# A fused attention and mixture-of-experts kernel: a narrower bias built ahead of the embeddings' scaling, another order of the vector engine's work in attention, and the first expert's tokens looked up ahead of the others

## The chip, the cores and the metric

One core of one Trainium2 chip runs the whole program. The metric is the device time of one execution in microseconds (us), as the median of three runs. The engines are PE (TensorE), DVE (VectorE), ACT (ScalarE), POOL (GpSimd) and SP (SyncE, which here only issues DMAs).

## The reference

```python
# attention: q, k, v are (2, 8, 768, 64)
scores = scale * np.matmul(q, k.transpose(0, 1, 3, 2))
keep = is_global | is_local          # first 8 keys, or the last 96 before the query
scores = np.where(keep, scores + bias, -1e9)          # bias = -slope(head) * distance
a = softmax(scores);  x = (a @ v) as (1536, 512) rows, a row per token
# first mixture, 8 experts, 512 -> 1024 -> 512
logits = normalised(x) @ normalised(expert_emb).T / tau
expert_idx = argmax(logits);  gate = softmax(logits)[expert_idx]
x = gate * (relu(x @ w1[e]) @ w2[e])          # e = expert_idx, per token
# second mixture, 4 dense experts
out = sum over e of p[:, e] * (relu(x @ w1[e]) @ w2[e])
```

## The kernel before

**Attention** works on head pairs. There are 4 pairs (`hp`, HP = 4), each with DUO = 12 tiles of 128 queries (6 of either batch), taken two at a time: a pair of tiles is one step, TWOS = 6 steps to a head pair, 24 in all. `pipeline(eng, stages, beside)` writes each engine's program: at step `now` it calls every stage in the order of the list, a stage "behind" by n for step now - n. The first head pair is unrolled and may have extra work after a step (`beside`), the next two are a loop, the last is unrolled again, and then the stages that are behind are drained.

On PE a step is `scores(now)` (L1555), `products(now-2)` (probabilities times values, L1583), `transposes(now-1)` (L1568) and `turn(now-3)` (L1599, which turns the output to rows and also gives the router's logits). On ACT it is the exponentials of the first tile (L637), `copy_out` (L666; L663 for the last step), the exponentials of the second tile, and `copy_probs` (L652), whose copies release the products. On DVE it is `normalise(now-4)` (both tiles: logits L1080, rows L1083), `denominators` (L1060), `first_max` and `second_max` (L1030: bias added, row minimum of the negated scores), `reciprocals` (L1068) between them, and `next_slopes` (L1053), which scales a third of the bias for the next head pair. `turn(m)` waits until the rows of step m - 1 are written.

**Ahead of attention** DVE squares the expert embeddings (L909), scales them (`scale_embeddings`, L913 to L920, which waits for ACT's square root), and builds the bias (`build_bias`, L924 to L929, 3 * 256 = 768 columns) from two constant tables that SP loads fourth (L442). PE meanwhile runs fillers: `keep_busy(n)` (L1504) multiplies zeros, 8 of them, 24 before the first scores, 24 after step 0 and 8 after `turn_embeddings` in step 1. `keep_embeddings` (L937 to L942) and `expert_weights` (L950 to L954) are DVE's extra work after steps 1 and 3. POOL splits the first expert's eight blocks of weights (L534, L369) during the first half of attention.

**After attention** SP stores each finished tile of rows to DRAM (L487), and ACT squares and sums each of the 12 (L682) and takes the roots (L684). `find_tokens` finds each expert's first 256 tokens: DVE makes a one-hot of the best expert (L967 to L974), PE counts ranks (L1524, L1526) and then runs 16 fillers, DVE turns the ranks into a lane number (L981) and picks (L984, L986), compares lane numbers with 0 to 127 for all 12 tiles in two halves (`spot`, L1003), PE multiplies lanes and picks for all experts at once (L1534), and DVE sums and converts (L995, L996). POOL then gathers the 256 rows of the first expert in two indirect DMAs (L540). This ends the conditional block that every engine is in. Behind it PE runs 16 fillers, transposes the gathered rows (`turn_x`, L1659), ACT rounds them (L689), DVE takes the remainder (`x_low_part`, L1314), and PE starts `hidden(-1, 0)` (L1670), the first expert's first product, which waits for both remainders. DVE has `count_chunks` and `place_chunks` (L1179 to L1209) ahead of the remainders. From there the mixtures are one long row of matmuls (L1670, L1684, L1743, L1760).

Of the kernel before, what the change touches and what calls it, by code (L numbers as in the profile page):

```python
# [11 lines left out]
ALU = mybir.AluOpType  # L12
# [3 lines left out]
P = 128  # L16
# [16 lines left out]
QKV = WOFF[-1] + WLEN[-1]  # L33
WPLACES = 2 * QKV
# [22 lines left out]
def fused_kernel(nc, qkv, limits, emb, tau, probs, wts, consts, out):  # L57
# [4 lines left out]
    with ExitStack() as ctx:  # L62
# [54 lines left out]
        junk = acc[:, GT // P - 1, :]  # L117

# [45 lines left out]
        norm_e = sb("norm_e", [E, 4])  # L164
# [34 lines left out]
        rel_t, key_t, mask_t, slope_t = (flat[:, C3 * i:C3 * i + C3] for i in range(4))  # L199
# [23 lines left out]
        bias_built = sem("bias_built")  # L223
        bias_ready = sem("bias_ready")
# [43 lines left out]
        lanes_ready = sem("lanes_ready")  # L268
        tokens_found = sem("tokens_found")
# [125 lines left out]
        def pipeline(eng, stages, beside=None):  # L395
# [15 lines left out]
            for now in range(TWOS, 2 * TWOS):  # L411
                for stage, behind in stages:
                    if now - behind < TWOS:
                        stage(HP - 1, now - behind)

        def apart(hp, m):

            return isinstance(hp, int) and hp == HP - 1 and m == TWOS - 1

# [17 lines left out]
        def _(sp):  # L437

            sp.dma_start(nraw[:, :, :].rearrange("p n a -> p (n a)"), limits.bitcast(I32)).then_inc(limits_ready, 16)
            sp.dma_start(emb_t, emb).then_inc(emb_ready, 16)  # L440
            sp.dma_start(tau_sb[:, 0:1], tau).then_inc(tau_ready, 16)
            sp.dma_start(flat[:, 0:2 * C3], consts[:, 3 * P:3 * P + 2 * C3]).then_inc(const_ready, 16)  # L442
# [6 lines left out]
            load_window(0, 0)  # L449
            sp.dma_start(ident, consts[:, 0:P]).then_inc(ident_ready, 16)  # L450
# [3 lines left out]
            sp.dma_start(tables[:, :], consts[:, 3 * P + 2 * C3 + S:]).then_inc(route_ready, 16)  # L454
# [75 lines left out]
        def _(pool):  # L530
# [16 lines left out]
            pool.wait_ge(xT_psum, 2)  # L547
            gather(idx_all[:, 2:4])
# [78 lines left out]
        def _(act):  # L627
            act.wait_ge(emb_sq, 1)
            nc.scalar.activation(norm_e[:, 1:2], norm_e[:, 0:1], ACT.Sqrt).then_inc(emb_root, 1)

            fast = flag_of(act)
            with act.If(fast > 0):
                def exp_probs(hp, i):
# [13 lines left out]
                def copy_probs(hp, m):  # L647
                    for i in (2 * m, 2 * m + 1):
                        act.wait_ge(transposed, hp * DUO + (i + 1))
                        if started(hp * DUO + (i - 3)):  # L650
                            act.wait_ge(pv_done, hp * DUO + (i - 3))
                        nc.scalar.copy(pt[:, i % 4], ps[:, 4 + i % 2, :].rearrange("p (h c) -> p h c", h=2)).then_inc(  # L652
                            probsT_ready, 1)
# [15 lines left out]
                pipeline(act, [(first_probs, 0), (copy_out, 2), (second_probs, 0), (copy_probs, 1)])  # L669
            with act.Else():  # L670
                act.dma_start(g_rel0, consts[:, 3 * P + 2 * C3:3 * P + 2 * C3 + S]).then_inc(rel0_ready, 16)
# [5 lines left out]

            for t in range(NT):
                act.wait_ge(x_written, (HP - 1) * DUO + t + 1)
# [209 lines left out]
        def _(dve):  # L889
# [32 lines left out]
            def build_bias():  # L922
# [5 lines left out]
                nc.vector.tensor_tensor(bias[:, 0, :], slope_t, mask_t, ALU.add)  # L928
                nc.vector.scalar_tensor_tensor(bias[:, 1, :], slope_t, 0.5, mask_t, ALU.mult, ALU.add).then_inc(bias_built, 1)  # L929
# [33 lines left out]
            def find_tokens():  # L963
# [17 lines left out]
                nc.vector.scalar_tensor_tensor(tok_f[:, 0, :], tok_i[:, 1, :], -128.0, tok_i[:, 0, :], ALU.mult, ALU.add)  # L981
                half = tok_i[:, 1, :].rearrange("p (t a) -> p t a", a=1).to_broadcast([P, NT, 2])
                for h in range(2):
# [3 lines left out]
                    picks[:, :, :, :],  # L987
                    onehot[:, 0:NT, :].rearrange("p t (e a) -> p t e a", a=1).to_broadcast([P, NT, E, 4]),
# [875 lines left out]
```

## Time and profile before

| | us |
|---|---|
| median of 3 runs | 826.78 (825.56 to 827.07) |
| the profiled execution: its time, its span | 826.08, 824.2 |
| PE busy, share of the span | 800.5, 97% |
| DVE, ACT, POOL busy | 433.6, 366.7, 431.2 |
| first matmul of the first expert | 126.12 after the span's start |

The profile is of one execution. All times of rows are counted from the span's start. "idle before" in square brackets is the time that an engine stood still ahead of an instruction, with what released it; "issue" is time for which the profile shows no wait.

### The profile page before, as it was taken

The numbers are of one execution on the slowest core, as the hardware profiler recorded it, in microseconds if no ns is written. First come the engines' busy times: TensorE is split into PE (matmuls) and PEld (weight loads), VectorE is DVE, ScalarE is ACT, GpSimd is POOL, SyncE is SP. The second block draws the span as 40 slices with busy tenths as digits, with TensorE's granted clock in tenths as the row PEclk, the third lists the DMA queues.
The fourth block names the chain that finished last, engine by engine and source line by source line (L and its number), as shares of the span: only waits on it lengthen the run. The fifth ranks groups of instructions, "written<-read, shape, count | busy, mean of one in ns | idle before, by whom it ended". The sixth has DMA issues, their size and how long they took to land.

```text
span 824.2 us, 13998 instructions
## 1 busy us (share of the span) xinstructions
PE 800.5 (97%) x5097; PEld 724.9 (88%) x5097; DVE 433.6 (53%) x905; ACT 366.7 (44%) x650; POOL 431.2 (52%) x249
## 2 busy tenths in 40 slices
PE   8899969999999999999999999999999999999996
PEld 6678759999999999889989988988988988988985
DVE  6887756776665577466334334357334334334332
ACT  5788853554555565332342342363342332333310
POOL 2730010011110049997676677679788577577512
PEclk9999969999999999999999999999999999999999
DMA  8677332663875622323212212211422212311002
GB/s 312 229 266 256 119 131 80 209 189 23 308 262 184 205 78 80 103 72 91 64 52 82 72 51 79 75 52 52 128 78 92 87 52 59 95 52 51 2 1 77
DMA packets 32652, 93.74 MB, mean 114 GB/s; under 512 B 7112, under 2 KB 7496, under 8 KB 32592
## 3 DMA queue, kind: packets, MB, share of 16 engines
q1 hardware_dynamic: 30192, 85.08, 32.6%
q0 software_dynamic: 2400, 7.87, 3.1%
q8 instruction: 37, 0.61, 0.3%
q14 instruction: 23, 0.19, 0.1%
HBM read 86.63 MB, written 6.30 MB: 113 GB/s over the span
## 4 chain that ended last, share of the span: by engine, by line
PE 91%; DVE 4%; ACT 3%; issue 2%; DMA 0%; DVEq 0%; POOL 0%; ACTq 0%
PE ps L1760 32%; PE ps L1743 28%; PE ps L1670 11%; PE ps L1684 11%; PE ps L1583 2%; PE ps L1504 2%; ACT arena L637 2%; PE ps L1568 2%; PE ps L1555 1%; PE ps L1659 1%; PE ps L1599 1%; DVE lg L1080 1%; DVE arena L1030 1%; ACT arena L652 1%; DVE xrow L1083 0%
## 5 line engine op out<-in xcount | busy, mean ns | idle before, releaser
L1760 PE MATMUL ps<-ring,h 128*128 128x512 f32 x1152 | 267.5, 390 | 0.0
L1760 PEld LDWEIGHTS ps<-ring,h 128*128 128x128 f32 x1152 | 216.1, 188 | 43.6
L1743 PE MATMUL ps<-x_early,ring 128*128 128x384 f32 x896 | 178.4, 338 | 0.3 <-ACT blocks L828 0.3
L1743 PEld LDWEIGHTS ps<-x_early,ring 128*128 128x128 f32 x896 | 157.4, 188 | 6.2 <-issue 0.9
L585 POOL TENSOR_TENSOR ring<-tsum,ring 128x1024 fp32r<-128x1024 f32 x32 | 81.4, 2544 | 92.4 <-ACT ring L786 92.4
L579 POOL TENSOR_TENSOR ring<-raw,ring 128x1024 fp32r<-128x1024 f32 x32 | 106.8, 3338 | 14.7 <-ACT ring L781 14.7
L1670 PE MATMUL ps<-x1T,ring 128*128 (+1 forms) x768 | 101.2, 284 | 1.6 <-DVE x1T L1314 1.6
L1684 PE MATMUL ps<-hT,ring 128*128 128x256 f32 x768 | 102.4, 285 | 0.0
L1441 DVE SCALAR_TENSOR_TENSOR h<-blocks,h 128x1536 fp32r<-128x1536 f32 (+2 forms) x33 | 75.1, 2274 | 47.2 <-ACT h L846 47.2
L1670 PEld LDWEIGHTS ps<-x1T,ring 128*128 128x128 f32 x768 | 96.1, 192 | 1.8 <-issue 1.8
L1684 PEld LDWEIGHTS ps<-hT,ring 128*128 128x128 f32 x768 | 96.0, 192 | 0.0
L1743 PE MATMUL ps<-x_late,ring 128*128 128x384 f32 x448 | 94.9, 338 | 0.1
L846 ACT ACTIVATE h<-blocks 128x1536 fp32r<-128x1536 f32 (+1 forms) x32 | 47.4, 1481 | 100.5 <-DVE blocks L1436 100.5
L828 ACT COPY blocks<-ps 128x384 f32<-128x384 f32 x32 | 15.3, 479 | 166.0 <-PE ps L1743 162.0
L1420 DVE TENSOR_TENSOR blocks<-blocks,ps 128x384 f32<-128x384 f32 x32 | 17.7, 553 | 135.6 <-PE ps L1743 135.0
L1743 PEld LDWEIGHTS ps<-x_late,ring 128*128 128x128 f32 x448 | 78.2, 188 | 2.1 <-issue 0.4
L592 POOL TENSOR_TENSOR ring<-raw,ring 128x1024 fp32r<-128x1024 f32 x32 | 77.7, 2429 | 0.0
L1329 DVE TENSOR_TENSOR ring<-raw,ring 128x1024 fp32r<-128x1024 f32 x56 | 68.2, 1222 | 14.5 <-ACT ring L714 14.0
L556 POOL TENSOR_TENSOR scrap<-cst 128x1 f32 x6 | 1.9, 322 | 121.8 <-DVE idx_now L1324 121.8
L714 ACT CAST ring<-raw 128x1024 fp32r<-128x1024 f32 x56 | 58.3, 1043 | 5.0 <-DMA raw<-wts 3.9
L637 ACT ACTIVATE arena<-arena,nmax 128x256 f32<-128x256 f32 x96 | 48.0, 501 | 18.5 <-DVE nmax L1030 18.3
L569 POOL TENSOR_TENSOR tsum<-raw 128x512 f32<-128x512 f32 x32 | 43.4, 1356 | 7.1 <-issue 2.5
(187 smaller groups left out, 882.9 us busy)
## 6 DMA issues: line engine op xcount, KB each, us to landing
raw<-wts SPq DMA_DIRECT2D x128, 512.0 KB, 3.7
win<-qkv SPq DMA_DIRECT2D x32, 320.0 KB, 4.2
win<-qkv SPq DMA_DIRECT2D x8, 384.0 KB, 3.6
x_rows<-xrow SPq DMA_DIRECT2D x12, 256.0 KB, 2.4
xrow<-consts SPq DMA_DIRECT2D x1, 768.0 KB, 4.2
xg<-x_rows,idx_now POOLq DMA_INDIRECT x14, 5.1
result<-acc,tokd POOLq DMA_INDIRECT x12, 3.7
idx_all<-token_of SPq DMA_DIRECT2D x10, 0.5 KB
```

Of the source, the lines that this page charges most:

```text
L579: nc.gpsimd.tensor_tensor(mixed_weights(q, 1, 0), raw[:, 2 * q % RAWS, :], mixed_weights(q, 0, 0).bitcast(F32), ALU.subtract).then_inc(w1_ ...
L585: nc.gpsimd.tensor_tensor(mixed_weights(q, 1, 1), tsum, mixed_weights(q, 0, 1).bitcast(F32), ALU.subtract).then_inc(w1_split, 1)
L592: nc.gpsimd.tensor_tensor(quarter(j, 1), raw[:, (2 * q + 1) % RAWS, :], quarter(j, 0).bitcast(F32), ALU.subtract).then_inc(w2_split, 1)
L637: ins = nc.scalar.activation(pr, pr, ACT.Exp, bias=nmax[:, i % 4, hh:hh + 1], scale=-1.0, accum_out=sums[:, i, hh, 0:1])
L714: nc.scalar.copy(quarter(j, 0), raw[:, j, :]).then_inc(high_act, 1)
L846: nc.scalar.activation(h2[:, q % 2, 0].rearrange("p f c -> p (f c)")[:, first:], cs[:, first:], ACT.Relu).then_inc(hid_high, 1)
L1329: nc.vector.tensor_tensor(quarter(j, 1), raw[:, j, :], quarter(j, 0).bitcast(F32), ALU.subtract).then_inc(split_done, 1)
L1441: nc.vector.scalar_tensor_tensor(h2[:, q % 2, 1].rearrange(r)[:, c0:c0 + cn], cs[:, c0:c0 + cn], 0.0, h2[:, q % 2, 0].rearrange(r)[:, c0:c ...
L1670: ins = nc.tensor.matmul(ps[:, h_bank(f), 0:CH], w1(wp, f, k), x1T[:, xp * KD + k, bass.ds(((p + 1) & 1) * CH, CH)], start=(k == 0 and n = ...
L1684: ins = nc.tensor.matmul(ps[:, d // 2, (d % 2) * CH:(d % 2) * CH + CH], w2(wp, f, d * P, P), hT[:, f % 4, hp_, :], start=(f == 0 and n == ...
L1743: ins = nc.tensor.matmul(ps[:, bank, 0:HT], mixed(q, wp, op, k), rows[xp][:, k0 + k, :], start=(first and k == 0 and m == 0), stop=(k == 1 ...
L1760: ins = nc.tensor.matmul(ps[:, t, :], h2[:, q % 2, hp_, i, t * P:t * P + P], w2(wp, 2 * j + i, 0, DM), start=(j == 0 and i == 0 and m == 0 ...
```

## The change

What it does, in the order of the program:

- The bias has BW = 2 * 256 + 16 = 528 columns when built. The third section, of 256 columns, is its own 16 first columns and 240 that equal columns of the second section; ACT copies those 240 (for both heads). DVE waits for the copy ahead of tile 2.
- ACT's queue issues the load of the tables (2 * 528 columns a partition); the first window of q, k and v moves ahead of tau on SP's queue. ACT runs one exponential of 8 elements right after its square root.
- `scale_embeddings` moves from ahead of the bias to after step 0. PE's 24 fillers before the first scores become 10, and the 8 in step 1 go. `keep_embeddings` moves from step 1 to step 2.
- `expert_weights` moves from step 3 to the end of the last head pair's steps.
- `normalise` is split by tile: the first ahead of `first_max`, the second between it and `second_max`.
- The last head pair's drain is written out, in another order; the last two tiles' transposes go to the banks of the scores; the last head pair makes no new slopes.
- Tokens are first found for expert 0 alone (4 columns instead of 32; DVE compares 8 of 12 tiles in two parts, ACT does the last 4 as relu(1 - (lane - n)^2) between its squares 4 and 5), summed straight to whole numbers; those of experts 1 to 7 follow in `find_others`, behind the conditional block.
- The 16 fillers there become 3, 8 and 4 around the two `turn_x`. DVE takes the remainders before `place_chunks`. `hidden(-1, 0)` starts on the rounded rows (8 matmuls) and waits for the remainders only before its last 4.

```diff
@@ build_bias, and the constants
-                nc.vector.tensor_tensor(bias[:, 0, :], slope_t, mask_t, ALU.add)
-                nc.vector.scalar_tensor_tensor(bias[:, 1, :], slope_t, 0.5, mask_t, ALU.mult, ALU.add).then_inc(bias_built, 1)
+                nc.vector.tensor_tensor(bias[:, 0, 0:BW], slope_t, mask_t, ALU.add)
+                nc.vector.scalar_tensor_tensor(bias[:, 1, 0:BW], slope_t, 0.5, mask_t, ALU.mult, ALU.add).then_inc(bias_built, 1)
@@ sync
             sp.dma_start(emb_t, emb).then_inc(emb_ready, 16)
-            sp.dma_start(tau_sb[:, 0:1], tau).then_inc(tau_ready, 16)
-            sp.dma_start(flat[:, 0:2 * C3], consts[:, 3 * P:3 * P + 2 * C3]).then_inc(const_ready, 16)
...
             load_window(0, 0)
+            sp.dma_start(tau_sb[:, 0:1], tau).then_inc(tau_ready, 16)
@@ gpsimd
             gather(idx_all[:, 0:2])
             pool.wait_ge(xT_psum, 2)
+            pool.wait_ge(idx_ready, 2)
             gather(idx_all[:, 2:4])
@@ scalar
+            act.dma_start(flat[:, 0:2 * BW], consts[:, 3 * P:3 * P + 2 * BW]).then_inc(const_ready, 16)
             act.wait_ge(emb_sq, 1)
             nc.scalar.activation(norm_e[:, 1:2], norm_e[:, 0:1], ACT.Sqrt).then_inc(emb_root, 1)
+            nc.scalar.activation(norm_e[:, 4:5], norm_e[:, 0:1], ACT.Exp, scale=0.0)
...
+                act.wait_ge(bias_built, 1)
+                nc.scalar.copy(bias[:, :, BW:], bias[:, :, WK + G:2 * WK]).then_inc(bias_whole, 1)
...
+                copy_probs(HP - 1, TWOS - 1)
+                copy_out(HP - 1, TWOS - 2)
+                copy_out(HP - 1, TWOS - 1)
...
+            def make_lanes(t0):
+                act.wait_ge(lane_known, 1)
+                for t in range(t0, NT):
+                    ins = nc.scalar.activation(lane_gap[:, t - t0, :], iota, ACT.Square, bias=tok_f[:, 0, t:t + 1], scale=-1.0)
+                ins.then_inc(lane_squared, 1)
+                act.wait_ge(lane_squared, 1)
+                nc.scalar.activation(lanes[:, t0:NT, :], lane_gap[:, 0:NT - t0, :], ACT.Relu, bias=1.0,
+                                     scale=-1.0).then_inc(late_lanes, 1)
             for t in range(NT):
+                if t == 4:
+                    make_lanes(2 * NT // 3)
@@ vector
                 nc.vector.tensor_tensor(
-                    picks[:, :, :, :],
...
-                spot(lanes, 0, lanes_ready)
+                    picks[:, :, 0, :], onehot[:, 0:NT, 0:1].to_broadcast([P, NT, 4]),
+                    pick[:, :, :, :].rearrange("p t h j -> p t (h j)"), ALU.mult).then_inc(picks_ready, 1)
+                for n in range(2):
+                    compare(lanes, 0, n * NT // 3, NT // 3, lanes_ready)
+                found_at(ps[:, 1, 0:4], 0, 2, 1)
+                nc.vector.tensor_tensor(
+                    picks[:, :, 1:, :],
...
                 square_embeddings()
-                scale_embeddings()
                 build_bias()
...
-                pipeline(dve, [(normalise, 4), (await_first, 0), (denominators, 3), (first_max, 0), (await_second, 0),
-                               (reciprocals, 3), (second_max, 0), (next_slopes, 0)],
-                         {1: lambda: keep_embeddings(4), 3: expert_weights})
+                pipeline(dve, [(normalise_first, 4), (await_first, 0), (denominators, 3), (first_max, 0),
+                               (normalise_second, 4), (await_second, 0), (reciprocals, 3), (second_max, 0),
+                               (next_slopes, 0)],
+                         {0: scale_embeddings, 2: lambda: keep_embeddings(3)})
+                expert_weights()
+                last_rows(TWOS - 4)
+                last_sums(TWOS - 3)
+                last_rows(TWOS - 3)
+                last_sums(TWOS - 2)
+                last_sums(TWOS - 1)
+                last_rows(TWOS - 2)
+                last_rows(TWOS - 1)
                 find_tokens()
...
             count_chunks()
+            found_at(ps[:, 2, 0:4 * (E - 1)], 2, 2 * (E - 1), 2)
+            x_low_part(-1, 0)
+            x_low_part(-1, 1)
             place_chunks()
             dve.wait_ge(off_ready, 1)
-            x_low_part(-1, 0)
-            x_low_part(-1, 1)
@@ tensor
-                keep_busy(24)
+                keep_busy(10)
...
-                         {0: lambda: keep_busy(24), 1: start_turn})
+                         {0: lambda: keep_busy(24), 1: turn_embeddings})
+                transposes(HP - 1, TWOS - 1)
+                turn(HP - 1, TWOS - 3)
+                products(HP - 1, TWOS - 2)
+                products(HP - 1, TWOS - 1, (0,))
+                turn(HP - 1, TWOS - 2)
+                products(HP - 1, TWOS - 1, (1,))
+                turn(HP - 1, TWOS - 1)
                 find_tokens()
...
+                steps = [(k, wp, xp) for k in range(KD) for wp, xp in ((0, 0), (0, 1), (1, 0))]
+                if f == 0 and isinstance(p, int) and p < 0:
+                    steps.sort(key=lambda step: step[2])
+                for n, (k, wp, xp) in enumerate(steps):
+                    if f == 0 and isinstance(p, int) and p < 0 and n == 2 * KD:
+                        pe.wait_ge(x_split, 2)
...
-            keep_busy(16)
+            find_others()
+            keep_busy(3)
             turn_x(-1, 0)
+            keep_busy(8)
             turn_x(-1, 1)
+            keep_busy(4, 0)
             hidden(-1, 0)
```

## Rows read from the trace of the kernel before

**Rows 1.** The page: the span, and the chain that ended last by engine.
```profile
span 824.2 us, 13998 instructions
...
PE 91%; DVE 4%; ACT 3%; issue 2%; DMA 0%; DVEq 0%; POOL 0%; ACTq 0%
```

**Rows 2.** Timeline of the opening: start us, duration us, engine, line, operation.
```profile
1.97 0.43 SPq L442 DMA_DIRECT2D xrow<-consts  x1
4.34 4.57 PE L1504 MATMUL ps<-order_b 128*128 128x256 bf16 x24 [1.37 <-issue]
5.03 0.08 DVE L913 MEMSET sums<- 128x24 f32 x1
6.63 0.62 DVE L924 TENSOR_SCALAR xrow<-xrow,nf 128x768 f32<-128x768 f32 x1
9.91 2.79 PE L1504 MATMUL ps<-order_b 128*128 128x256 bf16 x24
10.34 0.95 DVE L929 SCALAR_TENSOR_TENSOR arena<-xrow 128x768 f32<-128x768 f32 x1
12.63 1.14 PE L1555 MATMUL ps<-win 64*128 64x256 f32 x8
15.20 1.05 PE L1504 MATMUL ps<-order_b 128*128 128x256 bf16 x8
```

**Rows 3.** DMAs of the opening: size and us from issue to landing.
```profile
xrow<-consts SPq DMA_DIRECT2D x1, 768.0 KB, 4.2
```

**Rows 4.** Timeline of steps 3 to 5 of attention.
```profile
23.63 2.35 POOL L369 TENSOR_TENSOR ring<-raw,ring 128x1024 fp32r<-128x1024 f32 x1
23.88 2.17 DVE L954 TENSOR_TENSOR dprob<-dprob,dsum 128x48 f32<-128x48 f32 x1
24.73 1.15 PE L1583 MATMUL ps<-arena,win 128*64 128x128 f32 x16
30.85 1.12 PE L1583 MATMUL ps<-arena,win 128*64 128x128 f32 x16 [1.39 <-ACT arena L652]
```

**Rows 5.** Timeline of PE, products of four later steps.
```profile
34.66 1.15 PE L1583 MATMUL ps<-arena,win 128*64 128x128 f32 x16
69.16 1.12 PE L1583 MATMUL ps<-arena,win 128*64 128x128 f32 x16 [0.15 <-ACT arena L652]
72.81 1.11 PE L1583 MATMUL ps<-arena,win 128*64 128x128 f32 x16
99.17 1.12 PE L1583 MATMUL ps<-arena,win 128*64 128x128 f32 x16 [0.15 <-ACT arena L652]
```

**Rows 6.** Timeline of attention's end and of the tokens.
```profile
107.03 0.63 ACT L682 ACTIVATE acc<-xrow 128x512 f32<-128x512 f32 x1 [0.20 <-issue]
109.58 0.28 DVE L1083 TENSOR_TENSOR xrow<-ps,inv 128x128 f32<-128x128 f32 x1
113.37 0.17 DVE L981 SCALAR_TENSOR_TENSOR tok_f<-tok_i 128x12 f32<-128x12 int32 x1
114.24 1.82 DVE L1003 TENSOR_TENSOR lanes<-tables,tok_f 128x768 bf16<-128x768 f32 x2
116.72 0.17 DVE L996 CAST idx_all<-tok_f 128x16 int32<-128x16 f32 x1
116.73 1.28 ACT L684 ACT_TABLE_LOAD   x1
117.79 1.13 POOL L540 DMA_INDIRECT xg<-x_rows,idx_all  x1 [68.62 <-DVE idx_all L996]
```

**Rows 7.** The chain of waits from the tokens to the first expert.
```profile
116.46 3.05 issue
119.51 3.59 PE ps L1504 x16
123.10 0.87 PE ps L1659 x4
```

**Rows 8.** Windows: us, busy (instructions) of PE, PEld, DVE, ACT, POOL, then PEclk.
```profile
110.40:124.00 13.60, 9.20 (x63) 7.05 (x64) 8.02 (x30) 7.17 (x19) 2.09 (x2) 0.50 0.24 79
```

More of the change, by code:

```diff
@@ L198, in fused_kernel @@
         C3 = 3 * WK
-        rel_t, key_t, mask_t, slope_t = (flat[:, C3 * i:C3 * i + C3] for i in range(4))
+        rel_t, key_t, mask_t, slope_t = (flat[:, BW * i:BW * i + BW] for i in range(4))
         order_t = flat[:, 4 * C3:4 * C3 + 2 * P]
@@ L410, in pipeline, with turned_in @@
             pair(HP - 1, False)
[L411 to L414, printed above, removed]
         def apart(hp, m):
             return isinstance(hp, int) and hp == HP - 1 and m == TWOS - 1
+        def turned_in(hp, i):
+            return 2 * (i % 2) if apart(hp, i // 2) else 4 + i % 2
         def banks(hp, i):
@@ new lines, in found_at, with compare @@
+            def found_at(found, first, n, turn):
+                dve.wait_ge(tokens_found, turn)
+                with nc.allow_low_precision(reason="whole numbers below 2048, summed in float32 and then written as int32"):
+                    nc.vector.tensor_reduce(idx_all[:, first:first + n], found.rearrange("p (s j) -> p s j", j=2), AX.X,
+                                            ALU.add).then_inc(idx_ready, 1)
+            def compare(out, row, t0, n, ready):
+                nc.vector.tensor_tensor(
+                    out[:, t0:t0 + n, :], iota.rearrange("p (a c) -> p a c", a=1).to_broadcast([P, n, P]),
+                    tok_f[:, row, t0:t0 + n].rearrange("p (t a) -> p t a", a=1).to_broadcast([P, n, P]),
+                    ALU.is_equal).then_inc(ready, 1)
@@ L1049, in next_slopes @@
                     part = m - TQ // 2
-                    if part >= 0:
+                    if part >= 0 and not (isinstance(hp, int) and hp == HP - 1):
                         dve.wait_ge(max_ready, hp * DUO + (2 * m + 2))
@@ L1089, in _ @@
[L1089 to L1091 removed]
+                    i = 2 * m + a
+                    if a == 0:
+                        dve.wait_ge(inv_ready, two + 1)
+                    if a == 0 or apart(hp, m):
+                        dve.wait_ge(turned, two + 1 + a)
@@ L1562, in transposes @@
                         pe.wait_ge(probs_ready, n + 1)
-                        if started(n - 1):
+                        if started(n - 1) and not apart(hp, m):
                             pe.wait_ge(probsT_ready, n - 1)
@@ L1576, in products @@
                         pe.wait_ge(oT_ready, two)
-                    for i in (2 * m, 2 * m + 1):
+                    for i in (2 * m + a for a in tiles):
                         b, j = divmod(i, TQ)
```

117 lines of the change are left out of this document (64 added, 53 removed).

## The prediction

> **What bounds the kernel.** I read the page first: by the chain that ended last PE holds 91% of the span of 824.2 us [rows 1], and in the mixtures it is one row of matmuls. None of them is taken away, so the change can save only what it moves the first expert's first product, at 126.12 in the table. The question is how much earlier that matmul starts; behind it a microsecond is a microsecond. I then read the timeline up to there in four stretches. (a) In the opening DVE has one row of work and PE waits for it behind fillers [rows 2, 3]. (b) Steps 3 to 5 hold one hole of PE [rows 4]. (c) From 34.66 to 99.17 the products come at a steady pace, with a short wait for ACT in every second step [rows 5]. (d) From 99.17 on it is a chain through all engines, with PE's clock at half from 110.4 to 124 [rows 6 to 8].
>
> **(a) The opening.** The bias takes DVE from 6.63 to 10.34 + 0.95 = 11.29, 4.66 us for 768 columns [rows 2]. At 528 of 768 that is 3.2, and 3.3 with what each instruction costs whatever its width. Ahead of it the scaling took 5.03 to 6.63, which now falls behind the first minima. The tables landed at 1.97 + 4.2 = 6.17 [rows 2, 3]; with 528 KB instead of 768, issued some 1.2 us earlier by ACT, the same 4.2 puts them at 5.0 at the latest, so the bias runs from 5.1 to 8.4 and the first minimum is 2.9 us earlier. PE is then next: 10 fillers at 4.57 / 24 = 0.19 each end at 6.3 to 6.6, the scores of step 0 by 8.3 (twice their 1.14 if the clock is still low), the 24 fillers, which took 2.79 at the higher clock, by 11.1, and the scores of step 1 start there instead of at 12.63: 1.5 saved. The scaling on DVE (1.6) lies under those fillers: minima of step 0 from 8.4 to 9.8, scaling to 11.4, while the next scores are there only at 11.6. ACT's copy of 240 columns for both heads is no more than about 0.5, ahead of its first exponential, which waits for the first two minima anyway. The 8 fillers that go save 1.05 [rows 2]. Together 2.6. If the clock rises later than the fillers' start, they take up to twice 2.79 and (a) is worth 0; if PE waits for nothing else, 2.9. I take 2.6, since before, too, the clock had risen during the first row of fillers (0.19 each, then 0.12).
> ACT's early table costs and gains nothing: its load of 1.28 (the row of L684 is the same kind, [rows 6]) lies in time in which ACT waits for the bias; without this cover it would cost 1.3 once.
>
> **(b) `expert_weights`.** Five small instructions; the last took 2.17 and ended at 26.05, when POOL's subtraction (23.63 + 2.35 = 25.98) did [rows 4]. Products of steps 2 and 3 are 24.73 and 30.85 apart, 6.12 against 3.65 of an undisturbed step (69.16 to 72.81, [rows 5]): 2.47 lost. Out of there, they run at attention's end, where POOL does nothing, in some 1.0 us in which DVE waits for `turn` and no longer makes slopes. I take 2.4; bounds 1.5 (POOL still holds the slopes up) and 2.5. Uncovered in the new place, they would cost up to 1.0 once.
>
> **(c) The steady steps.** From 34.66 to 99.17 are 17 steps, 64.51 us, 3.79 a step; 17 times 3.65 is 62.05. The rest, 2.46, is the wait for `copy_probs`, which hangs on ACT's first exponential, and that on `first_max`. It now comes after one tile's normalising instead of two, some 0.45 us earlier (four instructions like L1083's 0.28, [rows 6]), twice what a pair of steps loses (0.2 to 0.4). The second minimum comes when it did, and PE's next limit is its own 3.65. Where POOL works, in the first half of attention, part will stay: 1.8, bounds 0.5 and 2.46.
>
> **(d) Attention's end and the tokens.** Counted in times of before. PE's last steady products are at 99.17, DVE's last row ends at 109.86, 10.7 later [rows 5, 6]. In the new order the last transposes follow at once in the scores' banks, two turns lie between the products, and the last row needs: turn(3) at 103.0, products(4) 103.5 to 104.6, products of tile 10, turn(4) 105.2, tile 11 by 106.2, its copy, turn(5) by 107.0, and the last row's four instructions to 107.8. That is 2.1 saved. Routing up to the lane numbers is the same, so they are there at 111.4 instead of 113.5. DVE then compares 8 tiles in 1.2 instead of 12 in 1.82 [rows 6]; ACT, free since its fourth square, needs about 1.8 for the last four, until 113.3. But PE has its 16 fillers, 3.59 at the lower clock [rows 7], to 113.9, so they and not the lanes set the end; the sum in whole numbers saves the cast, 0.2. Expert 0's numbers are known at 114.5 instead of 116.89, and the gather starts 0.9 later as before (116.89 to 117.79): 115.4.
> Leaving the block costs PE 3.05 [rows 7]; that stays, and `find_others` comes behind it at 117.4. With its 12 matmuls, 3 fillers, the rows' landing at about 119, the first `turn_x` (0.87), 8 fillers (1.8) and the second (up to 0.9), PE is at 122.5. ACT is as late: its squares 5 to 12, at (116.73 - 107.03) / 12 = 0.81 each [rows 6], start only after its lanes, 113.3, and end at 119.8; table load and roots 1.5, and the two roundings 0.6 each end at 122.6. The first product then needs no remainder: 122.8 to 123.3 against 126.12, 3.1 saved in all, of which DVE's remainders and `place_chunks` cost none: an estimate of 3 us of small instructions, under the three groups of 12 matmuls that run ahead of the first projection. Bounds: 1.5, if the first product meets the lower clock, and 4.0, if the clock does not fall before the ranks (PE's last turn ends at 107.0 and the one-hot comes some 2.6 later; whether that is idle enough the rows don't say) and only ACT binds.
> The gather is in the sum at its rows' length. The Trainium skill (SBUF — State Buffer, the warning on SWDGE) says that a DMA issued by POOL cannot write its descriptors while DVE holds the port that they share; DVE now writes seven eighths of the picks right behind the numbers. By that rule an overlap would delay the gather by up to that instruction, half a microsecond; no row here shows it, since the picks would end before POOL's start.
>
> **The sum.** 2.6 + 2.4 + 1.8 + 3.1 = 9.9. The profiled execution took 826.08 for its span of 824.2; it would take 816.2. The median of 826.78 is 0.7 above it, so 816.9.
>
> **The rivals.**
> *PE-bound attention stays where it is:* the normalising's split gives nothing (ACT's wait is taken over by the second minimum), and POOL holds DVE's slopes instead of `expert_weights`. For it speaks that POOL's subtraction holds DVE's instruction for nearly its whole 2.35 [rows 4], and against it that the wait is only 0.15 where POOL rests [rows 5]. (b) 1.5 and (c) 0: saved 7.2, 819.6.
> *The tail gives it back:* ACT is late with squares, or the first products run at the lower clock (the clock was low for 13.6 us here, [rows 8]). Then (d) is worth 0.6: saved 7.4, 819.4.
> *More than the sum:* the clock does not fall, or PE's fillers no longer bind anywhere: (a) 3.2, (d) 5: saved 12.4, 814.4.
> *Slower:* 22 fillers go from the opening, and PE stays at its lower clock through attention's first steps. A step at half rate costs up to 3.65 more [rows 5], so 2.7 such steps take the whole gain and 3.2 make the kernel slower by over 0.2%; with five it is 835. Against it: the only hole of PE that [rows 2] show is the 1.37 ahead of 4.34, which stays as long, and the fillers after step 0 stay. The Trainium skill (TensorE: Matmul & The Clock Gate, Part 1) calls the throttled clock the default that activity releases, and its rise variable from run to run; by it this case would be the likeliest way to a loss.
>
> **The numbers.** Forecast 0.60; attention bound elsewhere 0.15; tail gives it back 0.12; more than the sum 0.08; both of the first two rivals with a late clock, so that all is within 0.2%, 0.02; slower 0.03. 0.2% (1.65 us) is about what a measurement of this kernel can tell from no change. The bounds of (a) to (d) add up to 3.5 and 11.9; unlikely all at one end. From 813.5 (the third rival, with a little more) to 821.5 (the first two, and (a) short by 2) leaves out no more than 2 in 10; the forecast's own range is 815 to 818.5. Faster 0.95, same 0.02, slower 0.03.
>
> **What would show it.** (a) First L1030 minimum at 8.4, scores of step 1 at 11.0. (b) No step over 4 us up to 31. (c) Products 3.65 apart where POOL rests, with no wait for L652. (d) 8.6 between the last steady products and the last L1083 row; the gather 5.5 behind that; the first L1670 matmul at about 116.2, PEclk 1.00 from there; ACT's squares ending just ahead of its roundings. The prediction is wrong if the clock is low in the first steps, if a second stall of 3 us appears where an engine leaves the block, or if the first mixture's matmuls no longer stand back to back.

## The result and the profile after

The changed kernel takes 817.91 us (median of four runs, 816.85 to 818.6) against 826.9 (825.56 to 827.07) for the kernel before, run beside it: the ratio is 0.9894, 95% interval 0.9882 to 0.9907, so 9.0 us less. The prediction was 816.9 with a range of 813.5 to 821.5.

The profiled execution of after is the slowest of its four, 818.6 with a span of 816.8, so between the two profiled executions only 7.4 us of span are to be explained. First the page of after: its span, its chain by engine and one of the mixtures' rows of matmuls (busy, mean ns of one, idle time before).

```profile
span 816.8 us, 13981 instructions
...
PE 95%; DVE 2%; ACT 1%; issue 1%; DMA 1%; POOL 0%; DVEq 0%; ACTq 0%; POOLq 0%
...
L1842 PE MATMUL ps<-ring,h 128*128 128x512 f32 x1152 | 267.4, 390 | 0.0
```

The mixtures are still one row of matmuls that waits for nothing. PE's share of the chain went from 91% [rows 1] to 95%, since attention's steps wait less for the others: between 60 and 95 us before's chain runs through ACT's exponentials (L637) for 19.6%, and after's through PE alone. The timeline of the opening comes next (start, duration, engine, line, operation, and in brackets the idle time before with its releaser).

```profile
0.71 0.38 SPq L445 DMA_DIRECT2D nraw<-limits  x1
0.71 0.41 ACTq L635 DMA_DIRECT2D xrow<-consts  x1
...
3.25 0.17 DVE L926 CAST nf<-nraw 128x2 f32<-128x2 int32 x1 [3.25 <-DMA nraw<-limits]
...
5.23 2.31 PE L1566 MATMUL ps<-order_b 128*128 128x256 bf16 x10 [2.26 <-issue]
...
7.47 2.08 PE L1627 MATMUL ps<-win 64*128 64x256 f32 x8
...
9.44 0.42 DVE L1068 CUSTOM_DVE_ANT_0 arena<-ps,arena 128x256 f32<-128x256 f32 x1
9.48 2.81 PE L1566 MATMUL ps<-order_b 128*128 128x256 bf16 x24
...
11.25 1.32 DVE L945 TENSOR_SCALAR xrow<-xrow,norm_e 8x512 f32<-8x512 f32 x1
...
11.25 1.04 POOL L540 CAST ring<-raw 128x1024 fp32r<-128x1024 f32 x1 [10.23 <-DMA raw<-wts]
...
12.22 1.13 PE L1627 MATMUL ps<-win 64*128 64x256 f32 x8
```

The first minimum starts at 9.44, the second scores at 12.22, where before had them at 12.63 [rows 2]. PE began its fillers at 5.23 instead of 4.34 [rows 2]. That start hangs on DVE's first instruction, L926, with which it begins to turn the two limits into the flag that every engine branches on, and the limits landed later. The same DMA, first of before, then of after, in the view of its line:

```profile
DMA to landing us min/median/max: 1.6/1.6/1.6
```
```profile
DMA to landing us min/median/max: 2.5/2.5/2.5
```

The products on PE at the places of [rows 4] and [rows 5]:

```profile
23.44 1.11 PE L1655 MATMUL ps<-arena,win 128*64 128x128 f32 x16
27.07 1.14 PE L1655 MATMUL ps<-arena,win 128*64 128x128 f32 x16
30.72 1.14 PE L1655 MATMUL ps<-arena,win 128*64 128x128 f32 x16
...
93.60 1.14 PE L1655 MATMUL ps<-arena,win 128*64 128x128 f32 x16
```

The hole of step 3 is gone, and 17 steps from 30.72 take 62.88 us instead of 64.51. The chain of waits through the end of attention and the tokens (start, duration, what):

```profile
99.91 0.74 PE ps L1671 x4
...
100.75 0.36 DVE lg L1118 x2
...
102.61 0.21 DVE xrow L1121
...
105.24 3.43 PE ps L1566 x16
108.67 0.29 PE ps L1598 x12
...
108.99 0.17 DVE idx_all L1030
...
110.04 3.53 DMA xg<-x_rows,idx_all
...
113.61 1.12 PE ps L1734 x4
114.73 1.71 PE ps L1566 x8
116.44 0.85 PE ps L1734 x4
117.29 0.85 PE ps L1566 x4
118.14 3.95 PE ps L1752 x29
```

Behind the tokens it is now the gather that the chain goes through; PE's stop of 3.16 us where it leaves the block ends at 112.11 and lies under it. The first product starts at 118.14 instead of 126.12. The windows of that stretch (us, busy of PE, PEld, DVE, ACT, POOL, then PEclk, DMA share and GB/s):

```profile
104.00:106.00 2.00, 1.30 (x18) 1.09 (x19) 1.17 (x5) 0.84 (x4) 0.00 (x0) 0.78 0.53 191
106.00:108.00 2.00, 2.00 (x11) 1.42 (x10) 1.80 (x7) 1.70 (x5) 0.00 (x0) 0.50 0.00 0
...
112.00:118.00 6.00, 5.53 (x35) 3.98 (x35) 2.01 (x10) 4.80 (x11) 0.87 (x2) 0.50 0.27 87
...
119.00:122.00 3.00, 3.00 (x27) 3.00 (x27) 2.09 (x9) 0.77 (x2) 0.92 (x1) 1.00 0.65 175
```

PE's granted clock is at half for the fillers between the ranks and the lanes, and again from 112 until just behind the first product. In the opening the column PEclk reads 1.00 throughout, before and after, but the durations of the fillers don't agree with it. Of the 10 ahead of the first scores (ns of one, shortest, median and longest):

```profile
L1566 PE MATMUL ps<-order_b x10: 390/421/421, 5.2 to 7.1; 128*128 128x256 bf16 x10
```

The 16 behind the ranks have the same median of 421 ns at a PEclk of 0.50, and the 24 after step 0 one of 273. So where the text says that the opening ran at half rate, it is read from durations like these, and not from the column.

The sum of the pieces, each as a difference of two starts: products of step 2 come 1.29 earlier (24.73 to 23.44), the next step is 2.49 shorter (6.12 to 3.63), the one after it 0.16, the 17 steady steps 1.63, and from the last steady products to the first expert 2.41 (26.95 to 24.54). That makes 7.98; 0.3 of it is lost in the first products at the lower clock (by the first matmul of L1825 the lead is 7.64), and the span shows 7.4.

### The profile page after: what moved, and what is told of

Its sections match the earlier page's. It is cut to its first block, busy times and chain, and to the rows that moved or that the text cites. A ratio compares the mean times of both kernels' runs of the same rounds, so it can differ in the third digit from the quotient of the medians.

```text
span 816.8 us, 13981 instructions
## 1 busy us (share of the span) xinstructions
PE 798.3 (98%) x5086; PEld 722.9 (89%) x5086; DVE 427.8 (52%) x903; ACT 368.9 (45%) x657; POOL 430.2 (53%) x249
## 4 chain that ended last, share of the span: by engine, by line
PE 95%; DVE 2%; ACT 1%; issue 1%; DMA 1%; POOL 0%; DVEq 0%; ACTq 0%; POOLq 0%
PE ps L1842 32%; PE ps L1825 29%; PE ps L1752 11%; PE ps L1766 11%; PE ps L1655 3%; PE ps L1627 2%; PE ps L1640 2%; PE ps L1566 1%; PE ps L1671 1%; PE ps L1734 1%; ACT arena L649 1%; DMA xg<-x_rows,idx_all 0%; DMA nraw<-limits 0%; DVE lg L1118 0%; DVE h L1503 0%
## 5 line engine op out<-in xcount | busy, mean ns | idle before, releaser
L1825 PE MATMUL ps<-x_early,ring 128*128 128x384 f32 x896 | 178.3, 337 | 0.3 <-ACT blocks L855 0.3
L1825 PEld LDWEIGHTS ps<-x_early,ring 128*128 128x128 f32 x896 | 157.6, 188 | 6.1 <-issue 0.9
L1825 PE MATMUL ps<-x_late,ring 128*128 128x384 f32 x448 | 94.8, 338 | 0.2
L1825 PEld LDWEIGHTS ps<-x_late,ring 128*128 128x128 f32 x448 | 77.9, 188 | 2.5 <-issue 0.8
```

What stands on the lines that cost most here:

```text
L1825: ins = nc.tensor.matmul(ps[:, bank, 0:HT], mixed(q, wp, op, k), rows[xp][:, k0 + k, :], start=(first and k == 0 and m == 0), stop=(k == 1 ...
```

## The experiments

One edit each, to the kernel after unless said otherwise. Times are medians, with the ratio to the kernel before of the same batch and its 95% interval. Where two kernels are set against each other at a landmark, it is one profiled execution each.

**The limits' load.** The tables go back to SP's queue, right behind the limits, and ACT loads the 16 KB of the embeddings instead.

```diff
-            sp.dma_start(emb_t, emb).then_inc(emb_ready, 16)
+            sp.dma_start(flat[:, 0:2 * BW], consts[:, 3 * P:3 * P + 2 * BW]).then_inc(const_ready, 16)
...
-            act.dma_start(flat[:, 0:2 * BW], consts[:, 3 * P:3 * P + 2 * BW]).then_inc(const_ready, 16)
+            act.dma_start(emb_t, emb).then_inc(emb_ready, 16)
```

> The changed kernel, with the load of the bias tables issued by SP right behind the limits, and the embeddings' small load issued by ACT. Theory A (the opening gave half of what was forecast because the limits, 2 KB, landed at 3.23 instead of 2.35 beside ACT's table load, and every engine waits for the flag made of them): limits at 2.4, first minimum at 8.6 instead of 9.44, PE's fillers from 4.35, the second scores at 11.4 instead of 12.22, and the first matmul of the first expert 0.8 us earlier, at 117.3. Theory B (the opening is held by the second row of fillers and by ACT's exponentials, not by the start): the flag comes earlier, but the first expert's first matmul stays within 0.3 of 118.1.

818.05 us (0.9894, 0.9872 to 0.9916). The timeline of PE, and the landing of the limits in the view of their line:

```profile
4.59 2.31 PE L1566 MATMUL ps<-order_b 128*128 128x256 bf16 x10 [1.62 <-issue]
6.83 2.08 PE L1627 MATMUL ps<-win 64*128 64x256 f32 x8
8.84 3.74 PE L1566 MATMUL ps<-order_b 128*128 128x256 bf16 x24
12.51 1.13 PE L1627 MATMUL ps<-win 64*128 64x256 f32 x8
```
```profile
DMA to landing us min/median/max: 1.9/1.9/1.9
```

So the load beside it is what held the limits up: with it behind them they land after 1.9, and PE starts 0.64 earlier. Attention gained nothing (last steady products at 93.80, after's at 93.60), for the same 24 fillers took 3.74 instead of 2.81: by their durations (417 ns for the first ones, 273 for the later) the clock rose later within them. With the flag early, what sets the second scores is where in the fillers the clock rises. The first product came at 117.85 and not at the expected 117.3; what it is ahead of after's 118.14 comes from behind the tokens' ranks, where the clock stayed up (see the lanes below).

**Fewer fillers after step 0.** 24 become 12.

```diff
-                         {0: lambda: keep_busy(24), 1: turn_embeddings})
+                         {0: lambda: keep_busy(12), 1: turn_embeddings})
```

> The changed kernel with 12 fillers instead of 24 after step 0. Theory A (the second scores wait for the fillers, 9.48 to 12.29, nothing else): they start at 11.0, but DVE is busy with the embeddings' scaling until 12.84, so the minima of step 1 start at most 0.2 earlier than 13.07, and the first expert's matmul moves by 0.3 at most. Theory B (fillers alone held the opening): everything 1.2 earlier. Theory C (the fillers hold the clock up): with a hole in PE the clock is low again in steps 1 to 3 and the kernel is slower by over 2 us.

820.24 us (0.9927, 0.9898 to 0.9956): 2.3 slower than the kernel after. Attention was ahead by 0.9 (last steady products at 92.69), but leaving the block showed this on PE:

```profile
111.39 0.47 PE L1606 MATMUL ps<-picks,lanes 128*128 128x28 bf16 x11 [3.42 <-issue]
114.96 0.21 PE L1606 MATMUL ps<-picks,lanes 128*128 128x28 bf16 x1 [3.10 <-issue]
```

A second stop of 3.10 us stands in the middle of the 12 matmuls of `find_others`, with nothing to wait for, and the first product starts at 120.08 instead of 118.14. This is the second stall of which the prediction said that it would prove it wrong; it is not in the kernel after, and came when PE's program was 12 matmuls shorter ahead of it.

**The same, with the count kept.** 12 fillers after step 0, and the 12 others in the gap ahead of the one-hot.

```diff
+                keep_busy(12, 5)
                 pe.wait_ge(x_written, HP * DUO)
...
-                         {0: lambda: keep_busy(24), 1: turn_embeddings})
+                         {0: lambda: keep_busy(12), 1: turn_embeddings})
```

> The changed kernel with 12 fillers after step 0 and the other 12 in the gap in which PE waits for the one-hot (2.6 us). The run with 12 taken away had a second hole of 3.10 us in PE, in the middle of the 12 matmuls of find_others, on a release that the profile calls issue. Theory A (it belongs to where PE's instructions lie, and 12 matmuls further ahead put it back): no second hole, the first expert's matmul at 117.3 or earlier (0.9 earlier in the opening), time 1.0 below the changed kernel. Theory B (the hole came from the lower clock or from the earlier start): it stays and the time is as in the run with 12, about 820. The fillers in the gap should also keep the clock up through the 16 behind the ranks; then these take 1.8 instead of 3.4 and the lanes (108.25) bind instead: 0.4 more.

817.33 us (0.9887, 0.9865 to 0.9910), the lowest median of all, though less than 1 us below the kernel after. The timeline of PE:

```profile
104.61 1.91 PE L1566 MATMUL ps<-order_b 128*128 128x256 bf16 x16
...
111.16 0.50 PE L1607 MATMUL ps<-picks,lanes 128*128 128x28 bf16 x12 [3.13 <-issue]
...
117.20 4.54 PE L1753 MATMUL ps<-x1T,ring 128*128 128x256 f32 x36
```

With as many matmuls ahead of it, `find_others` runs in one piece again, though attention was ahead as in the run before: the second stop goes with what lies ahead in PE's program, not with the earlier start. The clock stayed up through the ranks, and the 16 fillers take 1.91 instead of 3.57. That the fillers ahead of the one-hot held it up isn't shown, since it stayed up without them in three other kernels (see the lanes below). The lanes bind then, so of those 1.7 us only 0.4 shows: the numbers come 15.12 behind the last steady products instead of 15.55.

**Normalising unsplit.** Both tiles ahead of `first_max`, as before.

```diff
-                pipeline(dve, [(normalise_first, 4), (await_first, 0), (denominators, 3), (first_max, 0),
-                               (normalise_second, 4), (await_second, 0), (reciprocals, 3), (second_max, 0),
+                pipeline(dve, [(normalise_first, 4), (normalise_second, 4), (await_first, 0), (denominators, 3),
+                               (first_max, 0), (await_second, 0), (reciprocals, 3), (second_max, 0),
```

> The changed kernel with both tiles' normalising ahead of the first minimum again, as before the change. Theory A (the split takes the wait for ACT's copies away): products again 3.8 apart where POOL rests, waits of 0.15 for the copies in every second step, 1.5 to 1.8 us slower in all. Theory B (the steady steps gained by something else, the removed slopes or another phase): steps stay at 3.65 and the time stays within 0.5.

820.22 us (0.9924, 0.9899 to 0.9948), 2.3 slower. Its products where POOL rests:

```profile
61.37 1.15 PE L1655 MATMUL ps<-arena,win 128*64 128x128 f32 x16
65.25 1.11 PE L1655 MATMUL ps<-arena,win 128*64 128x128 f32 x16 [0.15 <-ACT arena L664]
68.91 1.11 PE L1655 MATMUL ps<-arena,win 128*64 128x128 f32 x16
```

Steps of about 3.65 and 3.85 alternate (3.88 and 3.66 here), with the wait for ACT back; 17 steps take 64.34 against 62.88, and the first product comes at 119.39. The split is worth 1.5 in the steps, as step (c) said; the rest of the 2.3 is no more than executions of one kernel differ by (below).

**`expert_weights` alone.** The kernel before, with this one piece moved ahead of the drain.

```diff
+            if beside and "end" in beside:
+                beside["end"]()
...
-                         {1: lambda: keep_embeddings(4), 3: expert_weights})
+                         {1: lambda: keep_embeddings(4), "end": expert_weights})
```

> The kernel before with one edit: expert_weights behind the last head pair's steps, ahead of the drain. Theory A (DVE held by POOL in these five instructions costs 2.47): products of steps 2 and 3 at most 3.9 apart, everything behind 2.2 to 2.5 earlier, nothing lost at the end, time about 824.4. Theory B (POOL holds the slopes instead): 1.5. Theory C (they cost at the end what they gave at the start): within 0.5.

823.42 us against 826.73 for the before of its batch (0.996, 0.9945 to 0.9975): 3.3 less. Its products:

```profile
24.73 1.15 PE L1585 MATMUL ps<-arena,win 128*64 128x128 f32 x16
28.61 1.12 PE L1585 MATMUL ps<-arena,win 128*64 128x128 f32 x16 [0.16 <-ACT arena L654]
```

The step is 3.88 long instead of 6.12, 2.24 gained, and the next products 2.4 earlier. In this execution one later step, whose next products start at 52.26, was 4.94 long; the last steady products came 1.9 earlier, the first product of the first expert 2.7. Step (b), which took 2.4, holds as an edit of its own. The medians differ by more, 3.3, but the interval reaches from 2.1 to 4.5.

**The old drain.** `expert_weights` stays at the end, all else of the drain as before.

```diff
+            for now in range(TWOS, 2 * TWOS):
+                for stage, behind in stages:
+                    if now - behind < TWOS:
+                        stage(HP - 1, now - behind)
...
-                transposes(HP - 1, TWOS - 1)
-                turn(HP - 1, TWOS - 3)
-                products(HP - 1, TWOS - 2)
-                products(HP - 1, TWOS - 1, (0,))
-                turn(HP - 1, TWOS - 2)
-                products(HP - 1, TWOS - 1, (1,))
-                turn(HP - 1, TWOS - 1)
```

> The changed kernel with the drain of the kernel before (order of PE, ACT and DVE, banks of the last transposes), expert_weights ahead of it. Theory A (the new order is worth what the profiles show, 10.69 less 9.21): last row 10.7 behind the last steady products, time 1.5 longer than the changed kernel, about 819.4. Theory B (the saving there is only ACT's earlier exponentials, from the split): last row 9.5 behind, time within 0.5.

820.22 us (0.9925, 0.9901 to 0.9949). Its last rows on DVE, with the last steady products of PE ahead of them:

```profile
93.84 1.14 PE L1650 MATMUL ps<-arena,win 128*64 128x128 f32 x16
...
104.06 0.28 DVE L1124 TENSOR_TENSOR xrow<-ps,inv 128x128 f32<-128x128 f32 x1
```

104.34 - 93.84 = 10.5, against 9.21 with the new order (93.60 to 102.81): the order itself gives 1.3. The first product comes at 119.44, 1.3 later than after's. The medians are 2.3 apart, and what the rest is stays open.

**All lanes on DVE.** ACT's four tiles go back.

```diff
-                if t == 4:
-                    make_lanes(2 * NT // 3)
...
-                for n in range(2):
+                for n in range(3):
```

> The changed kernel with all 12 lane comparisons on DVE in three parts, none on ACT, whose squares are then no longer interrupted. Theory A (the 16 fillers at half clock, to 108.67, bind the token look-up, and ACT's late squares and table load bind the first rounding at 115.95): DVE's lanes end at 108.5, tokens as before, ACT's roundings free, first matmul up to 0.3 earlier, time within 0.4. Theory B (ACT's share of the lanes is worth its 0.6): the gather 0.6 later and the time 0.6 longer.

818.04 us (0.9895, 0.9871 to 0.9918): no difference that shows. But the two executions don't have the same clock. PE's timeline here:

```profile
105.30 0.21 PE L1584 MATMUL ps<-onehot,order_b 128*128 128x104 bf16 x1 [2.57 <-DVE onehot L999]
...
105.70 1.91 PE L1564 MATMUL ps<-order_b 128*128 128x256 bf16 x16
```

PE stood still for the same 2.57 us ahead of the one-hot as in the kernel after, with no filler added, and yet the 16 fillers ran at the full clock. So they did in the kernel with the limits' load moved and in the unsplit one (1.91 each), while they took 3.32 to 3.57 in after, its repeat, the kernel with 12 fillers and the one with three in the tail, behind the same 2.57: three of seven executions without fillers in that gap kept the clock, and all three with them (this is too few to tell the two apart).

That decides what ACT's share is worth. At the half clock the fillers end at 108.67 and cover either way of making the lanes: DVE's third part would end at about 108.5, ACT's four squares of 0.32 each and its relu of 0.63 end at 108.2. At the full clock the lanes bind, and the numbers come 15.38 behind the last steady products (94.21) here, but 15.11 and 15.09 behind them in those other two, where ACT makes its share. So this part of the change gives 0.3 where the clock stays up, and nothing in the profiled execution of after.

**Three fillers between the two `turn_x`**, eight before.

```diff
-            keep_busy(8)
+            keep_busy(3)
```

> The changed kernel with 3 instead of 8 fillers between the two transposes of gathered rows. Theory A (8 fillers at half clock, 1.71 us, hold the second transposes, whose rows landed at about 115): second transposes at 115.6 instead of 116.44, first expert's matmul at 117.3 instead of 118.14, and 0.8 less, unless the clock rises later than 118.8. Theory B (fewer busy columns, so the clock stays low longer): the first expert's first matmuls run at half rate for up to 3 us more, and the time is equal or longer by up to 1.5 us.

818.03 us (0.9894, 0.9872 to 0.9916). PE's timeline at the first product:

```profile
114.86 1.12 PE L1734 MATMUL ps<-cst,xg 128*128 128x128 f32 x4 [0.26 <-DMA xg<-x_rows,idx_all]
...
116.75 5.02 PE L1752 MATMUL ps<-x1T,ring 128*128 128x256 f32 x36
```

The product starts 1.3 earlier, at 116.84 by the chain, and the median is no lower for it. Of that lead 0.7 is this execution's own, since its last steady products already came at 92.87; the second gather binds as soon as the fillers don't, and the first 36 matmuls take 5.02 instead of 4.88.

**The pieces put together.** First 12 fillers after step 0, 17 in the gap, 3 in the tail, and the lanes on DVE; then the same with the limits ahead of the tables. Beside them the kernel after once more.

```diff
+                keep_busy(17, 5)
                 pe.wait_ge(x_written, HP * DUO)
...
-                         {0: lambda: keep_busy(24), 1: turn_embeddings})
+                         {0: lambda: keep_busy(12), 1: turn_embeddings})
...
-            keep_busy(8)
+            keep_busy(3)
```

> The changed kernel with 12 fillers after step 0 and 17 in the gap ahead of the one-hot, 3 instead of 8 between the transposes of gathered rows, and all lane comparisons on DVE. Each on its own moved the first expert's matmul by 0.5 to 0.9 or nothing. Theory A (they are different links of one chain: fillers at full clock ahead of the lanes, ACT free early, the second transposes bound by their rows alone): first matmul 1.5 to 2 us ahead of the changed kernel's 118.14, time about 816.2. Theory B (the clock is low at the first matmul and takes its saving back, as PE is busy for a shorter time ahead of it): time within 0.5 of the run with the fillers moved, 817.3.

> The same, and the bias tables on SP's queue behind the limits, the embeddings on ACT's. Theory A (the late limits cost 0.6 to 0.9 where the second row of fillers no longer swallows it): 0.6 below the run before, about 815.6. Theory B (the clock's rise lies where it did and the fillers and the first scores run longer at the lower clock instead): within 0.3 of it.

> The changed kernel itself once more, beside the two: 817.9 as measured, with the limits landing at 3.0 to 3.5 and the first matmul at 118 to 119; its spread tells what a single profile's landmarks are worth.

818.05 us (0.9901, 0.9885 to 0.9917) and 817.71 (0.9896, 0.9880 to 0.9912), against 819.05 (0.9905, 0.9889 to 0.9920) for the kernel after in this batch: 1.0 and 1.3 less, with ratios whose intervals all overlap. The first product of the first of them, and then the fillers of the repeated kernel after:

```profile
117.28 5.72 PE L1749 MATMUL ps<-x1T,ring 128*128 128x256 f32 x36
```
```profile
9.34 3.51 PE L1566 MATMUL ps<-order_b 128*128 128x256 bf16 x24
```

What the shorter tail gains, PE gives back at the half clock: its first 36 matmuls take 5.72 instead of 4.88, and end at 123.0 as after's do (theory B). With the limits ahead, and half the fillers to swallow it, the earlier flag does come through: the scores of step 1 start at 10.71 instead of 11.54 and the last steady products at 92.70 instead of 93.30. The first product then gains only 0.1 (117.24 by the chain, against 117.37), since PE's stop at leaving the block was 3.54 here and the second gather took 4.82 to land. The repeat tells how far one kernel differs from itself: the same 24 fillers took 3.51 instead of 2.81, one step took 5.05, and the first product came at 119.83 instead of 118.14 (118 to 119 was expected). So differences between medians under 1 us are not settled here, nor is a landmark of one execution good to better than that.

## Why the prediction was right, and which terms were mis-sized

The forecast case came: 817.91 against 816.9, within its own range of 815 to 818.5. All four parts saved time. Two of them saved less than said: against the sum of 9.9, 7.98 came at the first expert and 7.4 at the end of the profiled executions. That the medians are only 1.0 off the forecast, and not 2.4, is because the profiled execution of after is 0.7 above its median, while that of before was 0.7 below the median that the prediction stood on. That the medians meet within 1.0 is luck in that much. No run takes back the narrower bias alone, or the look-up for one expert alone, so what (a) and the part of (d) behind the rows are worth rests on landmarks and not on an edit of their own.

**(a) The opening: 2.6 said, 1.3 measured**, and between 0.4 and 1.7 over the six executions with this opening (after, its repeat, and the kernels with unsplit rows, with three fillers in the tail, with all lanes on DVE and with the old drain: their products of step 2 start between 23.00 and 24.35, before's at 24.73). The step that missed is the tables "issued some 1.2 us earlier by ACT, the same 4.2 puts them at 5.0": they did land early enough (0.71 + 3.7), and the bias's 3.3 was nearly right (5.89 to 9.40 is 3.5), but the move was costed at nothing for the 2 KB of limits issued at the same moment. These landed after 2.5 instead of 1.6, and DVE's bias and PE's fillers both stand behind the flag made of them: 0.9 late from the first. The 10 fillers then ran at half rate throughout (0.23 each, where 0.19 was counted), 0.35 more. Scores of step 1 came at 12.22 instead of 11.0, so 0.4 was saved there for 1.5, and the 8 fillers that went saved the rest. The limits' experiment shows the cause of the 0.9, and also that taking it away returns nothing by itself as long as the later rise of the clock takes it back. The scaling was said to cost nothing, and cost 0.1. Its L945 ran from 11.25 to 12.57, beside POOL's cast from 11.25 to 12.29 (with POOL at rest the same instruction of before took 0.47), and the minima of step 1 waited for it and the two memsets behind it until 13.07, 0.85 behind their scores, where before had 0.75.

**(b) `expert_weights`: 2.4 said, 2.5 measured** (6.12 to 3.63), and 2.24 to 2.4 alone. At attention's end the five took at most 0.23 each and ended at 96.19, before `turn(2)` did at 96.28: cover as named.

```profile
95.98 0.21 DVE L981 TENSOR_TENSOR dprob<-dprob,dsum 128x48 f32<-128x48 f32 x1
```

The last of them took 0.21, where beside POOL's subtraction it took 2.17 [rows 4]. The Trainium skill (SBUF — State Buffer, SBUF: two separate sides) calls the port pair that DVE and GpSimd share an exclusive lock; these two rows agree with it, and so does the 1.32 of L945 above.

**(c) The steady steps: 1.8 said, 1.63 measured**, and 1.46 by the unsplit kernel. Steps are 3.65 where POOL rests, without a wait for `copy_probs`; three waits of 0.6 in all are left, all before 58, in the half where POOL works. That is as the prediction had it, the remainder there included. A tile's rows are three instructions, from 101.78 to 102.26 in after, so its 0.45 was right, though not as "four instructions like L1083's 0.28".

**(d) The end: 3.1 said, 2.41 measured.** The rows were ready 1.48 earlier, counted from the last steady products, not 2.1 (9.21, said 8.6). Mis-sized are the turns between the products: four matmuls of `turn` standing alone take 0.76 and 0.74 on the chain, where 0.5 was counted as in a row. Behind the second of them the sum had the wrong path. It went on through tile 11's products, its copy and `turn(5)`; in the trace DVE's rows of the last two steps follow each other without a wait from 100.75 to 102.81, and by the chain they and not `turn(5)` set the end: 2.9 from the start of `turn(4)`, where 2.6 was counted. The old drain shows that the order is worth 1.3.

Behind the rows 0.93 was saved where 1.0 was said, but by another division. The 16 fillers did run at the lower clock (3.43 in the chain, said 3.59), and the numbers came 6.35 behind the last row where 6.7 was said. From there the gather binds, as the sum had it: its rows landed 20.0 behind the last steady products, said 19.8. Then it took 4.57 to the first product instead of 4.0, all at the half clock: 1.12 for the first `turn_x`, said 0.87, and 0.85 for four fillers that the sum didn't name. Where the 16 fillers kept the full clock, with the limits' load moved and with all lanes on DVE, the first product came 24.05 behind the last steady products instead of 24.54, so there (d) is worth 2.9. Among the prediction's signs, "the gather 5.5 behind that" doesn't follow from its own times (107.8 and 115.4 are 7.6 apart; 7.23 came), and PEclk wasn't 1.00 from the first product on, but only within a microsecond behind it. DVE's seven eighths of the picks ran from 109.06 to 109.56, ahead of POOL's start at 110.04, so what an overlap would do to the gather is not shown.

**The rivals.** Attention bound elsewhere: no, (b) came in full and (c) but for 0.2. The tail that gives it back: only in small, as the lower clock in the first products costs 0.3 here and up to 1.1 in the variants with a shorter tail (36 matmuls in 4.79 and 5.64 by the chain, before 4.54); ACT's squares did not bind. More than the sum: the clock fell before the lanes in this execution, and where it didn't, the lanes bound instead, and behind them in two of three cases the second gather. The loss by a clock staying low: the scores of step 0 did run at half rate (2.08 for 8), which the prediction named as a sign of being wrong and its sum had allowed for, but the fillers behind them brought the clock up before the scores of step 1, if not always at the same point of them. Fewer than 10 fillers ahead of the first scores were not tried.

**Open** is what sets the two stops of 3 us, and why the clock falls behind 2.57 us of rest in some executions and not in others. The Trainium skill (Runtime: NRT & Kernel Launch, Instruction fetch mechanics) says that a branch taken to an instruction outside the window held forces a fetch. The first stop agrees with it, standing where PE and DVE leave the block (3.16 and 2.34); ACT leaves it too, and goes on after 0.21. The second stands in straight code behind it, in the one profiled execution with 12 fillers, and went when 12 matmuls were put back ahead of it; that it is a fetch too is only argued.

## What to carry to other kernels

A load moved to a queue of its own to start early can hold up a tiny one issued at the same time, and if every engine waits for the tiny one, the move costs what it delays: cost it for both. A stage's small instructions on DVE are worth moving out of reach of POOL's long ones, and a chain that alternates between two engines is shortened by letting the waiting one's input be made first. Before a filler is taken out, look for what it covers: the clock's rise, the length of the program ahead of a branch, and the transfer that binds next.

## What the runs showed of the hardware

- A load of 2 KB took 1.6 us to land with the next large load issued 1.3 us behind it, and 2.3 to 2.8 with a load of 528 KB issued in the same tenth of a microsecond on another queue; with the large one right behind it on its own queue 1.8 to 1.9.
- The same row of 24 fillers, after the same matmuls, took 2.81, 3.51 and 3.74 us. Single fillers went from 417 ns to 273 within it, though the column of the granted clock reads 1.00.
- Leaving a conditional block stopped PE for 2.8 to 3.6 us in every kernel here and ACT for 0.21 in after, and with 12 matmuls fewer in the program a second stop of 3.10 came in straight code.
- Behind 2.57 us in which PE stood still, the granted clock fell during the next matmuls in four executions and stayed at 1.00 in three: 16 fillers then took 3.32 to 3.57 us, or 1.91.
